# Channel attention and two MLPs: softmax per channel half between matrix products, two w_in1 products inside the first group, warm-up products, wider squares

## The edit

- The last three blocks' scores are added for half 0 first, then for half 1. The sums of squares, the broadcast of 1/norm of q and the transposes of half 0 stand among the scores of half 1.
- Each half has its own maximum, exponentials, sum, reciprocal and staging; the transposes of half 1 stand behind two w_in1 products.
- Six w_in1 units stand ahead of the first group, two inside it; their staging is in the group too, and the forms of step 2 move into group 0, all later ones one group on.
- Six products of ones by ones stand ahead of the first scores.
- A whole block (both sides) is squared in one instruction and added in one; the last three blocks are no longer loaded in pieces. The blocks lie at other addresses.
- ScalarE's queue issues the four loads of q for the first block. Conversions of the first x tile and of the second are placed elsewhere.

Removed runs of lines are cut after their first line; they stand in the kernel above.

```diff
-    WHOLE = 9
...
+    CHUNK_AT = (28, 32, 36, 40, 0, 4, 8, 12, 16, 20, 24, 44)
+    LAST = KQ_LOADS - 1
+    LAST_ROWS = ROWS - LAST * GROUP
+    SPLIT = 9
+    QINV_AT, TRANSPOSE_AT = 5, 10
+    WARM = 6
+    AW_FIRST = ((0, 0), (1, 0), None, (2, 0), (0, 1), (1, 1), (3, 0))
+    AW_ORDER = ((0, 0), (1, 0), (2, 0), (0, 1), (1, 1), (3, 0), (2, 1), (3, 1))
+    STAGE_ORDER = ((0, 0), (1, 0), (2, 0), (0, 1), (1, 1), (2, 1), (3, 0), (3, 1))
...
-    FORMS_AT = {**{n: 3 + n for n in range(5)}, **{41 + g: STEPS + g for g in range(STEPS)}}
-    WO_AT = {0: (1,), 1: (2, 3), 2: (4,), 3: (5,), 4: (6, 7), **{42 + g: (STEPS + g,) for g in range(STEPS)}}
+    FORMS_AT = {**{n: 2 + n for n in range(6)}, **{41 + g: STEPS + g for g in range(STEPS)}}
+    WO_AT = {0: (1,), 1: (2,), 2: (3,), 3: (4, 5), 4: (6, 7), **{42 + g: (STEPS + g,) for g in range(STEPS)}}
...
-            sq = early[:, 58 * W:62 * W].rearrange("p (i n) -> p i n", i=2)
+            sq = [early[:, a * W:a * W + CHUNK].rearrange("p (s r c) -> p s r c", s=2, r=GROUP) for a in (76, 58)]
...
-            def load_rows(c, r, rows, loaded):
-                src = slice(c * GROUP + r, c * GROUP + r + rows)
-                sp.dma_start(chunks[:, c, 0, r:r + rows, :], k_rows[:, src, :]).then_inc(loaded, 16)
-                sp.dma_start(chunks[:, c, 1, r:r + rows, :], q_rows[:, src, :]).then_inc(loaded, 16)
+            def load_chunk(c):
+                rows = GROUP if c < LAST else LAST_ROWS
+                for side, src, whole in ((0, k_rows, k), (1, q_rows, q)):
+                    sp.dma_start(chunks[c][:, side, 0:rows, :],
+                                 src[:, c * GROUP:c * GROUP + rows, :]).then_inc(chunk_loaded[c], 16)
+                    if c == LAST:
+                        sp.dma_start(chunks[c][0:REST, side, rows, :], whole[ROWS * P:TOKENS, :]).then_inc(chunk_loaded[c], 16)
...
             for r in range(GROUP):
-                load_rows(0, r, 1, row_loaded[r])
-            for c in range(1, WHOLE):
-                load_rows(c, 0, GROUP, chunk_loaded[c])
+                sp.dma_start(chunks[0][:, 0, r, :], k_rows[:, r, :]).then_inc(row_loaded[r], 16)
+            for c in range(1, KQ_LOADS):
+                load_chunk(c)
                 if c == 1:
                     sp.dma_start(tau_t[:, :], tau.partition_broadcast(P)).then_inc(tau_loaded, 16)
-            for side, src in ((0, k), (1, q)):
-                sp.dma_start(chunks[0:REST, REST_AT[0], side, REST_AT[1], :], src[ROWS * P:TOKENS, :]).then_inc(rest_loaded, 16)
-            for i, (c, r, rows) in enumerate(PIECES):
-                load_rows(c, r, rows, piece_loaded[i])
             load_x(0)
...
-            def stage_aw(g):
...
+            def stage_aw(b, m):
+                act.wait_ge(exp_inv_ready, m + 1)
+                act.wait_ge(aw_summed, AW_ORDER.index((b, m)) + 1)
+                if 2 * b >= STAGES:
+                    act.wait_ge(fa_ready, 2 * b - STAGES + 2)
+                for j in range(2):
+                    dst = stage[(2 * b + j) % STAGES]
                     src = aw_ps[b][m][:, j * C:(j + 1) * C].rearrange("p (i n) -> p i n", i=2)
                     to = dst[:, A11:A21 + 1:A21 - A11, :] if m == 0 else dst[:, A12:A22 + 1:A22 - A12, :]
-                    nc.scalar.activation(to, src, ACT.Copy, scale=exp_inv[:, m:m + 1]).then_inc(aw_staged, 1)
+                    last = nc.scalar.activation(to, src, ACT.Copy, scale=exp_inv[:, m:m + 1])
+                last.then_inc(aw_staged, 1)
...
+            def softmax_exp(m):
+                act.wait_ge(max_ready, m + 1)
+                nc.scalar.activation(expd[:, m, :], scores[:, m, :], ACT.Exp, bias=neg_max[:, m:m + 1],
+                                     accum_out=exp_sum[:, m:m + 1]).then_inc(exp_ready, 1)
+
+            def copy_eT(m):
+                act.wait_ge(eT_summed, m + 1)
+                nc.scalar.activation(eT[:, :, m * P:(m + 1) * P], eT_ps[m], ACT.Copy).then_inc(eT_ready, 1)
...
+            q_rows = q[0:ROWS * P, :].rearrange("(p r) c -> p r c", p=P)
+            for r in range(GROUP):
+                act.dma_start(chunks[0][:, 1, r, :], q_rows[:, r, :]).then_inc(row_loaded[r], 16)
...
-            for side in range(2):
...
+            nc.scalar.activation(ssum, chunks[0], ACT.Square).then_inc(squared, 1)
+            for c in range(1, KQ_LOADS):
+                act.wait_ge(chunk_loaded[c], 32 if c < LAST else 64)
+                wait(act, square_added, c - 2)
+                if c < LAST:
+                    nc.scalar.activation(sq[c % 2], chunks[c], ACT.Square).then_inc(squared, 1)
+                else:
+                    nc.scalar.activation(sq[c % 2][:, :, 0:LAST_ROWS], chunks[c][:, :, 0:LAST_ROWS], ACT.Square)
+                    nc.scalar.activation(sq[c % 2][0:REST, :, LAST_ROWS], chunks[c][0:REST, :, LAST_ROWS],
+                                         ACT.Square).then_inc(squared, 1)
+
+            round_x(0, B11)
+            round_x(0, B21)
+            act.wait_ge(scored, 1)
+            nc.scalar.activation(raw[:, 0, :], score_ps[0], ACT.Copy).then_inc(raw_ready, 1)
             act.wait_ge(normsq_ready, 1)
             nc.scalar.activation(root[:, :], normsq_ps, ACT.Sqrt).then_inc(root_ready, 1)
             nc.scalar.activation(table_t[:, 1:2], table_t[:, 1:2], ACT.Exp)
-            act.wait_ge(scored, 1)
...
+            round_x(0, T1)
+            round_x(0, T2)
+            round_x(0, T3)
+            softmax_exp(0)
+            round_x(0, B22)
+            copy_eT(0)
+            act.wait_ge(scored, 2)
+            nc.scalar.activation(raw[:, 1, :], score_ps[1], ACT.Copy).then_inc(raw_ready, 1)
+            softmax_exp(1)
+            round_x(0, T4)
+            stage_aw(0, 0)
+            copy_eT(1)
+            stage_aw(1, 0)
+            stage_aw(2, 0)
+            stage_aw(0, 1)
+            round_wo(0)
             round_forms(0)
-            round_wo(0)
-            stage_aw(2)
-            stage_aw(3)
+            stage_aw(1, 1)
             round_forms(1)
-            stage_aw(4)
-            stage_aw(5)
-            round_forms(2)
-            stage_aw(6)
 
             X_AT = {0: (B11,), 1: (B21, T1), 2: (T2,), 3: (T3, B22), 4: (T4,)}
-            X_FIRST = {5: (B11, B21, T1), 6: (T2, T3, B22), 7: (T4,)}
+            X_FIRST = {6: (B11, B21, T1, T2), 7: (T3, B22, T4)}
...
-                if n == 0:
-                    stage_aw(7)
                 for i in WO_AT.get(n, ()):
                     round_wo(i)
                 if n in FORMS_AT:
                     round_forms(FORMS_AT[n])
+                if n == 0:
+                    stage_aw(2, 1)
...
+                    if n == 0:
+                        stage_aw(3, 0)
+                        stage_aw(3, 1)
...
-                    dve.wait_ge(aw_staged, 2 * (i + 1))
+                    dve.wait_ge(aw_staged, STAGE_ORDER.index((i // 2, 1)) + 1)
...
+            def softmax_max(m):
+                dve.wait_ge(raw_ready, m + 1)
+                if m == 0:
+                    dve.wait_ge(qinv_summed, 1)
+                nc.vector.scalar_tensor_tensor(out=scores[:, m, :], in0=raw[:, m, :], scalar=kinv[:, m:m + 1],
+                                               in1=qinv_ps, op0=ALU.mult, op1=ALU.mult).then_inc(scores_ready, 1)
+                dve.wait_ge(scores_ready, m + 1)
+                nc.vector.tensor_reduce(neg_max[:, m:m + 1], scores[:, m, :], AX.X, ALU.max,
+                                        negate=True).then_inc(max_ready, 1)
+
+            def softmax_inv(m):
+                dve.wait_ge(exp_ready, m + 1)
+                nc.vector.tensor_scalar(exp_sum_eps[:, m:m + 1], exp_sum[:, m:m + 1], 1e-9, None,
+                                        ALU.add).then_inc(exp_sum_ready, 1)
+                dve.wait_ge(exp_sum_ready, m + 1)
+                nc.vector.reciprocal(exp_inv[:, m:m + 1], exp_sum_eps[:, m:m + 1]).then_inc(exp_inv_ready, 1)
...
+            for c in range(1, KQ_LOADS):
+                dve.wait_ge(squared, c + 1)
+                wait(dve, square_added, c - 1)
+                if c < LAST:
+                    nc.vector.tensor_tensor(ssum, ssum, sq[c % 2], ALU.add).then_inc(square_added, 1)
+                else:
+                    nc.vector.tensor_tensor(ssum[:, :, 0:LAST_ROWS], ssum[:, :, 0:LAST_ROWS], sq[c % 2][:, :, 0:LAST_ROWS],
+                                            ALU.add)
+                    nc.vector.tensor_tensor(ssum[0:REST, :, LAST_ROWS], ssum[0:REST, :, LAST_ROWS],
+                                            sq[c % 2][0:REST, :, LAST_ROWS], ALU.add).then_inc(square_added, 1)
+            dve.wait_ge(square_added, LAST)
+            nc.vector.tensor_tensor(ssum[:, :, 0:2], ssum[:, :, 0:2], ssum[:, :, 2:4], ALU.add).then_inc(sums_folded, 1)
+            dve.wait_ge(sums_folded, 1)
+            nc.vector.tensor_tensor(ssum[:, :, 0], ssum[:, :, 0], ssum[:, :, 1], ALU.add).then_inc(sums_folded, 1)
+
+            add_x(0, T1)
+            add_x(0, T3)
```

(161 more changed lines are left out.)

12 lines of the change are left out of this document (removed).

## The program it belongs to

```python
def _attn_ref(q, k, v, tau):
    qn = q / (np.linalg.norm(q, axis=1, keepdims=True) + 1e-06)   # norm of each channel over the 6080 tokens
    kn = k / (np.linalg.norm(k, axis=1, keepdims=True) + 1e-06)
    s = kn.transpose(0, 2, 1) @ qn / tau                          # 256 x 256 scores
    s = s - s.max(-1, keepdims=True)
    a = np.exp(s)
    a /= a.sum(-1, keepdims=True) + 1e-09
    return (v @ a).astype(np.float32)

def _moe_ref(x, w_in, w_out):       # w_in 256 x 2048, w_out 2048 x 256
    h = x @ w_in
    r = np.maximum(h, 0.0)
    return ((r * r) @ w_out).astype(np.float32)

def _moe2_ref(x, w_in, w_out):
    h = x @ w_in
    relu6 = np.clip(h + 3.0, 0.0, 6.0)
    return ((h * relu6 / 6.0) @ w_out).astype(np.float32)

def reference(...):                 # attention, then the two MLPs, one after the other
    return _moe2_ref(_moe_ref(_attn_ref(q, k, v, tau), w_in1, w_out1), w_in2, w_out2)
```

## Baseline

| | |
|---|---|
| time, median of 3 runs | 1058.92 us (1056.65 to 1059.09) |
| the profiled execution's own time | 1057.45 us |
| its span in the trace | 1055.7 us |
| TensorE (PE) busy | 1039.0 us, 98% of the span |
| VectorE (DVE) busy | 780.7 us, 74% |
| ScalarE (ACT) busy | 726.9 us, 69% |
| granted TensorE clock, mean | 0.997 |

### Profiler output for the unedited kernel

The page is one execution under the profiler, slowest core; times in us unless marked ns, Lnnn a source line. Parts: engine busy times, 40 slices in busy tenths (PEclk is TensorE's granted clock), DMA queues, the critical chain, the costliest instruction groups (busy, mean ns, idle before and its releaser), DMA issues.

```text
span 1055.7 us, 13605 instructions
## 1 busy us (share of the span) xinstructions
PE 1039.0 (98%) x4560; PEld 857.1 (81%) x4560; DVE 780.7 (74%) x1230; ACT 726.9 (69%) x1275; POOL 0.9 (0%) x8
## 2 busy tenths in 40 slices
PE   7979999999999999999999999999999999999998
PEld 6838888888888888888887888888888888888887
DVE  4778877666767757667988877877877887876765
ACT  5577777667767758667887667757657666765664
POOL 0000000000000000000000000000000000000000
PEclk9999999999999999999999999999999999999999
DMA  8910011101101101001122011011011010000100
GB/s 321 350 41 1 1 40 41 40 1 40 41 0 41 38 1 41 29 32 51 54 87 68 1 40 41 1 41 41 0 40 41 1 38 7 35 1 1 40 1 38
DMA packets 22294, 46.61 MB, mean 44 GB/s; under 512 B 1873, under 2 KB 11985, under 8 KB 22225
## 3 DMA queue, kind: packets, MB, share of 16 engines
q1 hardware_dynamic: 22224, 45.75, 12.4%
HBM read 33.29 MB, written 12.45 MB: 43 GB/s over the span
## 4 chain that ended last, share of the span: by engine, by line
PE 96%; ACT 1%; DVE 1%; DMA 1%; SPq 1%; issue 0%; DVEq 0%; ACTq 0%
PE sums L808 16%; PE sums L809 16%; PE sums L810 16%; PE bank_x L783 8%; PE bank_x L784 8%; PE bank_x L785 8%; PE bank_y L785 4%; PE bank_y L784 4%; PE bank_y L783 4%; PE sums L729 3%; PE bank_z L785 2%; PE bank_z L783 2%; PE bank_z L784 2%; DMA early<-q 1%; PE sums L769 1%; PE bank_x L769 1%
## 5 line engine op out<-in xcount | busy, mean ns | idle before, releaser
L593 DVE SCALAR_TENSOR_TENSOR g_lo<-work,g_hi 128x512 fp32r<-128x512 f32 (+1 forms) x384 | 261.8, 682 | 55.3 <-ACT g_hi L376 49.6
L808 PE MATMUL sums<-g_hi,wo_hi 128*128 128x512 f32 (+1 forms) x768 | 297.8, 388 | 0.1
L809 PE MATMUL sums<-g_lo,wo_hi 128*128 128x512 f32 (+1 forms) x768 | 297.8, 388 | 0.0
L810 PE MATMUL sums<-g_hi,wo_lo 128*128 128x512 f32 (+1 forms) x768 | 297.7, 388 | 0.0
L365 ACT ACTIVATE work<-work 128x512 f32<-128x512 f32 (+1 forms) x192 | 120.4, 627 | 233.6 <-DVE work L569 186.6
L376 ACT ACTIVATE g_hi<-work 128x512 fp32r<-128x512 f32 (+1 forms) x384 | 235.7, 625 | 21.9 <-DVE work L587 12.9
L808 PEld LDWEIGHTS sums<-g_hi,wo_hi 128*128 128x128 f32 x768 | 144.3, 188 | 29.7 <-DVE g_lo L593 0.5
L810 PEld LDWEIGHTS sums<-g_hi,wo_lo 128*128 128x128 f32 x768 | 144.2, 188 | 28.9
L809 PEld LDWEIGHTS sums<-g_lo,wo_hi 128*128 128x128 f32 x768 | 144.2, 188 | 28.7
L569 DVE TENSOR_TENSOR work<-bank_x,work 128x512 f32<-128x512 f32 (+1 forms) x96 | 65.6, 684 | 83.1 <-PE bank_x L785 46.0
L587 DVE SCALAR_TENSOR_TENSOR work<-work 128x512 f32<-128x512 f32 (+1 forms) x144 | 98.3, 683 | 10.6 <-ACT work L365 0.9
(11 more groups left out here) (119 smaller groups left out, 1338.2 us busy)
## 6 DMA issues: line engine op xcount, KB each, us to landing
work<-vT SPq DMA_DIRECT2D x5, 1024.0 KB, 5.2
yT<-work SPq DMA_DIRECT2D x10, 512.0 KB, 2.9
work<-yT SPq DMA_DIRECT2D x5, 1024.0 KB, 5.1
outT<-work SPq DMA_DIRECT2D x10, 512.0 KB, 2.6
early<-k SPq DMA_DIRECT2D x8, 512.0 KB, 9.4
early<-q SPq DMA_DIRECT2D x8, 512.0 KB, 10.7
work<-w_in SPq DMA_DIRECT2D x4, 512.0 KB, 11.1
early<-w_out SPq DMA_DIRECT2D x4, 512.0 KB, 11.4
```

The costliest lines, as they stand in the source:

```text
L593: nc.vector.scalar_tensor_tensor(out=g_lo[:, kk, 0:w], in0=gate_t[:, kk, 0:w], scalar=(1.0 if n < HALF_N else 1.0 / 6.0), in1=g_hi[:, kk, ...
L808: nc.tensor.matmul(out, w_hi, a_hi, start=first, stop=False)
L809: nc.tensor.matmul(out, w_hi, a_lo, start=False, stop=False)
L810: ins = nc.tensor.matmul(out, w_lo, a_hi, start=False, stop=final)
```

## Forecast, written ahead of the run

The prediction took TensorE to set the pace, with idle and slow time at the softmax and first group. At most 3.2 + 1.85 + 3.45 + 1.7 + 1 = 11.2 us could go, less 4.7, leaving 6.5: 1052.4 us, range 1049.0 to 1056.0.

## Measured

New time over old: 0.9932, so faster.

The changed kernel takes 1049.75 us (median of 6 runs, 1049.24 to 1053.0), the kernel before 1057.12 us over its 6 runs (1055.22 to 1059.09). The ratio is 0.9932, with a 95% interval of 0.9919 to 0.9945: 7.4 us less. The forecast was 1052.4 us, 6.5 us less than the median known then.

The account below looks back on a forecast made before the run.

Parts of the forecast that it names:

- Everything after 84 us stays.: Rest of the kernel behind 84 us: bound by TensorE, so its time was to stay unchanged.
- The softmax's bare 3.2 us: Between last score (51.7) and first w_in1 product (55.84): 4.1 us, transposes fill 0.85, 3.2 us of softmax bare.
- the 1.85 us of lower clock: Eight w_in1 passes behind the softmax: 5.29 us where eight later ones take 3.44; 1.85 us could go.
- The first group's 3.45 us: First group: TensorE busy 6.55 of 10 us, a hole of 3.45 us for two products to fill.
- 1.7 us of clock: The 10 us after the first group's hole: clock granted 0.83, costing about 1.7 us more.
- The earlier start: Start: four early loads issued from ScalarE's queue instead of SyncE's take 1 to 1.9 us off, say 1.
- The 4.7 us taken back: Deduction from the 11.2 us at most, for new waits, added staging and a possible further clock loss; leaves 6.5 us.
- New waits ahead of the first group: Norms need the last block's square, addition and folds; first group waits for its forms: 1.5 to 2.5 us estimated.
- The 2 us for a longer chain in the first group: First group: three more staging steps in ScalarE's and VectorE's chain, which already set its pace, about 2 us.
- a second fall of the clock: First group: a hole that stays may cost the clock once more; part of the 4.7 us taken back.
- 11.2 less 4.7: Whole forecast: 3.2 + 1.85 + 3.45 + 1.7 + 1 = 11.2 us at most, 4.7 taken back, leaving 6.5 us.
- The case for the other side: Both new waits long, lower clock stays, extra staging delays next groups' rounding: about 1059.5 us; slower had chance 0.03.

## Afterwards

### Why the prediction was right, and which of its terms were not

**The main cause.** The gain is time in which TensorE, which sets the pace all through, stood idle or ran at the lower clock in the first 84 us: before, waits of 2.86 us in the softmax and 3.45 us in the first group, with the clock at 0.83 behind each (1.85 and about 1.6 us), and scores that begin later by 1.4 to 1.8 us. Three parts of the change carry it. With the scores' split, the two products in the first group and the four loads on ScalarE's queue undone together (and the warm-up products, which alone change nothing: 1049.93 us), the kernel took 1057.29 us, ratio 0.9988 to the kernel before; with all of them it takes 1049.75 us, ratio 0.9932. The difference is 5.9 of the 7.4 us. Undone one at a time, the split cost 2.2 us, the products 1.7 us, and the loads 1.7 us by the ratios, and the intervals of these three singly still touch the change's; that each has its own effect rests on the traces too, and on the three together. What the remaining 1.3 us (0.2 to 2.3) come from was not tried.

How much of it is clock can be estimated from the runs. The kernel before had a mean granted clock of 0.994 to 0.998 in 27 of 28 runs beside the experiments; in the one with 1.000 it took 1054.35 us. The changed kernel had 1.000 in four of six, 1049.24 to 1050.81 us, and its one run at 0.998 took 1053.0 us. With the clock full in both, about 4.6 us of the 7.4 are left (1054.35 less 1049.75, with only one such run of the kernel before, from another batch), so about 2.8 us went with the clock.

**"Everything after 84 us stays."** Right but for 0.5 us. Group 2 begins 7.6 us earlier (91.95 to 84.36 us), the first store of y is 7.6 us earlier, the end 7.1 us.

**The softmax's bare 3.2 us and the 1.85 us of lower clock.** Both went: TensorE is busy 10.00 of 10 us from 50 to 60 us at a clock of 1.00. The hole was a little too large in the forecast: four passes of the broadcast (L752, from 51.53 us) stood in it, and the waits recorded there were 2.52 and 0.34 us, 2.86. What filling it brought in place depends on the norms. Half 1's scores fill the hole only once the norms are there, and in the changed kernel's trace TensorE waited 1.87 us for them. With both halves' scores added together again, the hole was 2.31 us, and the first w_in1 product started at 52.94 us: 0.2 us later than in that trace, and 1.4 us later than in another execution of the same code up to there, where the wait was 0.24 us. The same kernel also lost the clock, 1.74 us in four passes, and 2.2 us in all by the ratios. The Trainium skill's page "TensorE: Matmul & The Clock Gate", section "What's actually happening", says that the throttled clock is the default state and activity releases it; these rows agree, with the first four w_in1 passes at 3.65 us behind the hole and at 1.91 us without it.

**The first group's 3.45 us and 1.7 us of clock.** The hole is filled: with the two products ahead of the group again, 1.30 + 1.42 us of waiting came back in it and the way from the first w_in1 product to the first store was 2.0 us longer. The clock term was not shown by it: the clock stayed at 1.00 behind that hole in the trace. It fell in the kernel before, whose first group had waits of 1.30 and 2.15 us; eight passes behind them were spread over 3.38 us (80.35 to 83.73) where eight at the full clock take 1.83, so the term is nearer 1.55 than 1.7 us.

**The earlier start, put at 1 us.** Too small. The third block's scores start at 13.76 instead of 15.60 us, 1.84 us (14.17 in another execution of the same code, 1.43 us), and with q's four loads back on SyncE's queue the kernel took 1052.95 us, ratio 0.9948, 1.7 us worse. With those loads back the third block's square started at 15.38 instead of 13.74 us, TensorE waited 3.37 us for the second block, and the clock fell to 0.83 there. The Trainium skill's page "Perfetto Trace Analysis", section "DMA Optimizations", says that balancing the issuing over several engines may help where descriptor generation is the bottleneck; here eight issues in a row took SyncE to 4.4 us, and on two queues the last of them ended at 2.6 us.

**The 4.7 us taken back.** This was the term that held least. New waits ahead of the first group were put at 1.5 to 2.5 us; the changed kernel's trace has 1.87 for the fold (the last addition over the sums of squares, which the norms need) and 1.20 for the forms, 3.07 us. The fold's wait is no fixed price, though. With the same code up to the first group it was 0.24 us in another execution, and without the warm-up products 0.38 us: the last block's square started at 37.80 and 38.12 us there, at 39.02 in the changed kernel's trace, and the scores began 0.4 and 0.6 us later. It is what is left when TensorE outruns transfers and squares. The 2 us for a longer chain in the first group did not come: from the start of the group's first product to that of its last it took 7.9 us before (71.43 to 79.31) and 7.4 us after (64.65 to 72.02). After the change TensorE's own work fills the group, so this alone does not give the chain's length. With the two products put back ahead of the group and the other engines' lists left as changed, the group took 7.1 us (65.67 to 72.81) with its waits: the chain of ScalarE and VectorE had not grown. Why it is shorter in spite of the added staging was not tried. Behind it only two waits appeared, 0.42 and 0.18 us, both in the second group. The rest of the 4.7, 0.7 us for a second fall of the clock, did not come either in this trace.

**The sum.** 11.2 less 4.7 gave 6.5 us; measured were 7.4. In the changed kernel's trace the terms come out as 2.86 + 1.85 + 3.45 + 1.55 + 1.84 = 11.6 us gone and 1.87 + 1.20 + 0.42 + 0.18 = 3.7 us taken back, 7.9 us, against the 7.6 us by which the first store moved. So the start was 0.8 us too small, the group's chain 1.4 us and the second fall of the clock 0.7 us too dear, and against this the waits about 1 us too cheap and the hole and clock 0.5 us too large; that these partly cancel is luck. The time of 1049.75 lies near the lower end of the range, 2.65 us below the forecast: 0.9 us are the larger gain, and 1.8 us come from the kernel before, which took 1057.12 us over six runs and not the 1058.92 of its first three. The case for the other side (both new waits 3 us, the clock's 1.85 + 1.7 us not won, 3.2 us of delay) was given as 1059.5 us; by its own terms it comes to 1058.92 + 1.55, about 1060.5.

### What to carry to other kernels

When one engine sets the pace, a hole costs its length and what the clock does afterwards: price both, and ask of the work moved into a hole whether its own inputs are ready. Here filling a hole of 2.31 us moved the next product by 0.2 us in one trace, because a wait of 1.87 us took its place, and by 1.4 us against another execution. Products that feed only later steps (here two of 1.72 us) can stand inside a stretch whose length another chain sets; measure that stretch from its first product to its last, 7.9 us here before, and not by the busy shares of the other engines. The first transfers deserve a look at the issuing queue: four issues moved to a second queue were worth 1.7 us by the ratios in a kernel that is 98% TensorE. Before two traces are compared to a tenth of a microsecond, compare two executions of the same code: here they differed by 1.2 us at 52 us.

### What the runs showed of the hardware that was not expected

- Holes of like size did not always lower the clock. It was granted 0.83 (in a slice of 10 us) behind waits of 1.75 + 0.56 us, behind 2.52 + 0.34 us and behind one of 3.37 us, and fell behind 1.30 + 2.15 us; it stayed 1.00 behind 1.30 + 1.42 us and behind one wait of 1.87 us. What separates these was not tried.
- The same kernel does not get the same clock in every run: the kernel before had a mean of 1.000 once (1054.35 us) and 0.994 to 0.998 in its 27 other runs beside the experiments (1055.92 to 1061.09 us).
- A late transfer can fill or empty a wait much later. In the changed kernel's trace the seventh block's square waited 2.18 us for its transfer, at 25.51 us; the last block's square then came 1.22 us later than in another execution of the same code, and the wait for the fold was 1.87 instead of 0.24 us.
